# Attention and two expert layers on one core: v's two parts as one stationary operand, halves of the output added on VectorE

**Profile.** How to read it: one execution, slowest core, us unless ns; L and a number is a source line. 1 busy time by engine, 2 the same in 40 slices (tenths; PEclk the granted TensorE clock), 3 DMA queues, 4 the chain that set the end, 5 groups by cost and what they waited for, 6 DMA issues and landing times.

```text
span 801.1 us, 15309 instructions
## 1 busy us (share of the span) xinstructions
PE 729.2 (91%) x4211; PEld 615.0 (77%) x4212; DVE 468.4 (58%) x1149; ACT 388.7 (49%) x830; POOL 241.8 (30%) x248
## 2 busy tenths in 40 slices
PE   3899999999987999999999999879999899989971
PEld 2788888888875788888888877668888788878851
DVE  3878788788854676767676765743512372615124
ACT  3778787888860233423232333253522472626246
POOL 1756666575735212443313111000100100000002
PEclk9999999999999999999999999999999999999995
DMA  6463636455305230101000001774711184434310
GB/s 161 117 151 98 164 92 155 110 141 125 97 9 169 59 119 28 66 27 65 26 13 26 13 27 54 249 253 158 264 54 40 60 292 166 164 126 163 134 40 7
DMA packets 36711, 85.77 MB, mean 107 GB/s; under 512 B 5232, under 2 KB 9328, under 8 KB 36656
## 3 DMA queue, kind: packets, MB, share of 16 engines
q1 hardware_dynamic: 32112, 73.81, 31.4%
q0 software_dynamic: 3680, 9.75, 3.2%
q10 hardware_dynamic: 864, 1.59, 0.6%
HBM read 69.04 MB, written 18.44 MB: 109 GB/s over the span
## 4 chain that ended last, share of the span: by engine, by line
PE 60%; DVE 3%; ACT 3%; issue 2%; ACTq 0%; POOL 0%; DVEq 0%; POOLq 0%
PE ffn_h_ps L1521 13%; PE ffn_h_ps L1553 13%; PE ffn_y_ps L1432 13%; PE ffn_h_ps L1412 11%; PE ffn_ct_ps L1536 2%; PE ffn_g_ps L1447 2%; PE ffn_ct_ps L1421 2%; PE ffn_h_ps L1576 1%; PE ffn_h_ps L1590 1%; PE ffn_h_ps L1491 1%; PE ffn_g_ps L1441 1%; ACT moe_hid L1056 1%; ACT moe_ht_hi L1060 1%; ACT w_hi L1076 1%; DVE w_raw L1151 0%
## 5 line engine op out<-in xcount | busy, mean ns | idle before, releaser
L970 POOL DMA_INDIRECT out<-moe_y,moe_token x27 | 30.2, 1118 | 260.3 <-ACT moe_y L1066 259.8
L1228 DVE TENSOR_TENSOR moe_ht_lo<-ffn_ct_ps,moe_ht_hi 128x1024 fp32r<-128x1024 f32 x27 | 33.0, 1223 | 84.5 <-ACT moe_ht_hi L1060 84.5
L379 DVE TENSOR_REDUCE att_neg_max<-att_s_ps 128x1 f32<-128x512 f32 (+3 forms) x112 | 58.0, 542 | 36.1 <-PE att_s_ps L484 21.2
L298 ACT CAST att_pt_hi<-att_t_ps 128x512 fp32r<-128x512 f32 (+2 forms) x128 | 58.0, 479 | 42.4 <-PE att_t_ps L508 37.3
L386 DVE TENSOR_TENSOR att_pt_lo<-att_t_ps,att_pt_hi 128x512 fp32r<-128x512 f32 (+2 forms) x128 | 66.6, 541 | 1.8 <-ACT att_pt_hi L298 1.4
L1521 PE MATMUL ffn_h_ps<-w_hi,moe_x_hi 128*128 x152 | 62.2, 409 | 4.1 <-DVE w_lo L1238 2.1
L1238 DVE TENSOR_TENSOR w_lo<-w_raw,w_hi 128x1024 f32 x48 | 55.6, 1220 | 17.3 <-ACT w_hi L1076 16.2
L1553 PE MATMUL ffn_h_ps<-w_hi,moe_ht_hi 128*128 x152 | 61.6, 405 | 2.5 <-DVE moe_ht_lo L1228 2.3
L489 PE MATMUL att_s_ps<-att_k_hi,att_q_st 128*128 128x512 f32 (+3 forms) x128 | 50.5, 396 | 12.9 <-DVE att_k_lo L395 12.2
L934 POOL DMA_INDIRECT routed<-ffn_row,ffn_place_u x18 | 18.8, 1046 | 139.7 <-DVE ffn_place_u L1215 123.3
L1056 ACT ACTIVATE moe_hid<-ffn_h_ps 128x1024 f32<-128x1024 f32 x27 | 27.8, 1029 | 68.2 <-PE ffn_h_ps L1521 61.8
(11 more groups left out here) (260 smaller groups left out, 1980.7 us busy)
## 6 DMA issues: line engine op xcount, KB each, us to landing
w_raw<-in_w SPq DMA_DIRECT2D x64, 512.0 KB, 5.5
att_k_raw<-in_kT SPq DMA_DIRECT2D x32, 288.0 KB, 4.5
att_q_raw<-in_qT SPq DMA_DIRECT2D x32, 288.0 KB, 4.3
moe_x_row<-routed SPq DMA_DIRECT2D x25, 258.0 KB, 3.2
routed<-ffn_padding SPq DMA_DIRECT2D x20, 258.0 KB, 5.1
att_v_raw<-in_v SPq DMA_DIRECT2D x32, 160.0 KB, 3.1
att_w_raw<-in_w_in SPq DMA_DIRECT2D x8, 256.0 KB, 4.3
att_w_raw<-in_w_out SPq DMA_DIRECT2D x8, 256.0 KB, 4.2
```

The lines of the kernel that those rows point to most:

```text
L298: done = nc.scalar.copy(dst(pt_hi), src)
L379: done = v.tensor_reduce(neg_max[:, b, c:c + 1], score[u][:, c0:c0 + min(P * (i + 1), SEQ)], AX_X, ALU.max, negate=True)
L1228: v.tensor_tensor(ht_lo[:, :], ht_ps[:, :], ht_hi[:, :].bitcast(F32), ALU.subtract).then_inc(ht_lo_ready, 1)
```

**Timings so far.**

| | before |
|---|---|
| median of three (range) | 805.24 us (804.44 to 806.88) |
| profiled execution's own time | 803.02 us |
| its span in the profile | 801.1 us |
| granted TensorE clock, mean of the span | 0.981 |
| busy over the span | TensorE 91%, VectorE 58%, ScalarE 49%, GpSimd 30% |
| busy in the 30 us from 90 to 120 us | TensorE 28.70, VectorE 24.86, ScalarE 23.61, GpSimd 19.57 us |
| granted clock in that stretch | 1.00 |
| start of GpSimd's cast of v, head 0, in two pairs that follow each other | 91.80 and 105.61 us |
| VectorE subtraction from PSUM, 128x512 and 64x128 | 0.68 and 0.27 us |

**Task.**

```python
def _attn_ref(q, k, v):                      # 4 batches, 8 heads, 576 positions, 64 columns
    scores = scale * np.matmul(q, k.transpose(0, 1, 3, 2))
    mask = block_i >= block_j                # blocks of 64 positions
    scores = np.where(mask, scores, -1000000000.0)
    scores = scores - np.max(scores, axis=-1, keepdims=True)
    attn = np.exp(scores)
    attn = attn / (np.sum(attn, axis=-1, keepdims=True) + 1e-09)
    return np.matmul(attn, v).astype(np.float32)
...
def reference(**kwargs):
...
    x = np.ascontiguousarray(attn_out.transpose(0, 2, 1, 3)).reshape(B * S, H * D)
    x = _moe_ref(x=x, **moe_kwargs)          # x @ w_in, softmax-gated unit, layer norm, @ w_out
    return _moe2_ref(x=x, **moe2_kwargs)     # top-1 of 8 experts: relu(x @ w1) @ w2
```

**Change tried.** The two parts of v lie side by side in one buffer of 128 columns. A product of p_hi with all 128 columns gives v_hi's product in the upper 64 rows of the PSUM bank (0 to 63) and v_lo's in rows 64 to 127; a second product, p_lo with the first 64 columns, adds to rows 0 to 63. In the last group of the bank the order is turned, so that the 128-row product closes the sum. ScalarE copies rows 0 to 63 to xT as before, and VectorE then adds rows 64 to 127 from PSUM to xT: four new operations a pair. The cast of q to fp32r moves from VectorE to GpSimd, ahead of GpSimd's subtraction; only pair 0 keeps it on VectorE. A bank is free after VectorE's addition, and no longer after ScalarE's copy.

```diff
-        v_hi = sb("v_hi", [P, 2, KT, HD], F32R)
-        v_lo = sb("v_lo", [P, 2, KT, HD], F32R)
+        v_st = sb("v_st", [P, 2, KT, 2 * HD], F32R)
...
-            def low_q(i, b):
+            def split_q(i, b):
+                wait_alone(pool, q_in, 32 * (i + 1), walked)
+                g.tensor_copy(q_st[:, b], q_raw[:, :].rearrange("p (h s) -> p h s", h=2)).then_inc(q_high, 1)
                 pool.wait_ge(q_high, i + 1)
                 g.tensor_tensor(q_st[HD:P, b], q_raw[HD:P, :].rearrange("p (h s) -> p h s", h=2),
                                 q_st[HD:P, b].bitcast(F32), ALU.subtract).then_inc(q_split, 1)
...
-                g.tensor_copy(v_hi[:, h], raw).then_inc(v_high, 1)
+                g.tensor_copy(v_st[:, h, :, 0:HD], raw).then_inc(v_high, 1)
                 pool.wait_ge(v_high, 2 * i + h + 1)
-                g.tensor_tensor(v_lo[:, h], raw, v_hi[:, h].bitcast(F32), ALU.subtract).then_inc(v_split[h], 1)
+                g.tensor_tensor(v_st[:, h, :, HD:2 * HD], raw, v_st[:, h, :, 0:HD].bitcast(F32), ALU.subtract).then_inc(v_split[h], 1)
...
+            def sum_lo(h, p):
+                dve.wait_ge(lo_moved, 2 * p + h + 1)
+                x = xT[HD * h:HD * h + HD, bass.ds(p * SEQ, LOW)]
+                v.tensor_tensor(x, o_lo[HD:P, 0:LOW], x, ALU.add).then_inc(lo_copied, 1)
+
+            def sum_hi(h, p):
+                dve.wait_ge(hi_moved, 2 * p + h + 1)
+                x = xT[HD * h:HD * h + HD, bass.ds(p * SEQ + LOW, SEQ - LOW)]
+                v.tensor_tensor(x, o_hi[HD:P, 0:SEQ - LOW], x, ALU.add).then_inc(hi_copied, 1)
...
                 if back:
                     invert(p - 1, 1 - b)
                     low("M1", p - 1, 1 - b)
-                if has(p + 1):
-                    high_q(p + 1, 1 - b)
+                    sum_hi(0, p - 1)
                 row_max("C", p, b)
                 low("L0", p, b)
+                if back:
+                    sum_lo(0, p - 1)
                 row_max("L1", p, b)
                 low("M0", p, b)
                 if has(p + 1):
                     low_k(p + 1, 1 - b)
                 row_max("M1", p, b)
                 low("D", p, b)
+                if back:
+                    sum_hi(1, p - 1)
                 row_max("L0", p + 1, 1 - b)
                 low("C", p, b)
                 if back:
+                    sum_lo(1, p - 1)
                     scale_out(p - 1, 1 - b)
...
             low("M1", LAST, 1)
             invert(LAST, 1)
+            for h in (0, 1):
+                sum_hi(h, LAST)
+                sum_lo(h, LAST)
             scale_out(LAST, 1)
...
             def products(out, h, pieces, first, final):
-                steps = [(x, *s) for x in pieces for s in ((v_hi, pt_hi), (v_hi, pt_lo), (v_lo, pt_hi))]
-                for a, ((j, q0, q1, base), vs, ps) in enumerate(steps):
+                both, high = (2 * HD, pt_hi), (HD, pt_lo)
+                steps = [(x, *s) for x in pieces[:-1] for s in (both, high)]
+                steps += [(pieces[-1], *s) for s in ((high, both) if final else (both, high))]
+                for a, ((j, q0, q1, base), m, ps) in enumerate(steps):
                     k = P if j < 4 else SEQ - 4 * P
-                    done = t.matmul(out[0:HD, q0 - base:q1 - base], vs[0:k, h, j, :],
+                    done = t.matmul(out[0:m, q0 - base:q1 - base], v_st[0:k, h, j, 0:m],
                                     ps[0:k, h, j * PT_STEP + q0:j * PT_STEP + q1],
                                     start=(first and a == 0), stop=(final and a == len(steps) - 1))
```

More of the change, by code:

```diff
@@ L114, in attention @@
         pv_hi = [sem("pv_hi_0"), sem("pv_hi_1")]
+        lo_moved, hi_moved = sem("lo_moved"), sem("hi_moved")
         lo_copied, hi_copied = sem("lo_copied"), sem("hi_copied")
@@ L261, in pair @@
                         pool.wait_ge(v_split[1], p)
-                    low_q(p + 1, 1 - b)
+                    split_q(p + 1, 1 - b)
                     pool.wait_ge(q_split, p + 2)
@@ L302, in copy_lo @@
                 act.wait_ge(pv_lo[h], p + 1)
-                nc.scalar.copy(xT[HD * h:HD * h + HD, bass.ds(p * SEQ, LOW)], o_lo[0:HD, 0:LOW]).then_inc(lo_copied, 1)
+                nc.scalar.copy(xT[HD * h:HD * h + HD, bass.ds(p * SEQ, LOW)], o_lo[0:HD, 0:LOW]).then_inc(lo_moved, 1)
             def copy_hi(h, p):
@@ L307, in copy_hi @@
                 nc.scalar.copy(xT[HD * h:HD * h + HD, bass.ds(p * SEQ + LOW, SEQ - LOW)],
-                               o_hi[0:HD, 0:SEQ - LOW]).then_inc(hi_copied, 1)
+                               o_hi[0:HD, 0:SEQ - LOW]).then_inc(hi_moved, 1)
             def high_k(i, b):
```

**Forecast.** The prediction took TensorE to be the limit in steady attention. 15 pairs x 0.9 us = 13.5 us, less 1.5 us at the stage's end, gave a 12 us gain: 793 us, range 784 to 804.

**Outcome.** The kernel now needs 2.2% more time.

The changed kernel takes 823.76 us (819.62 to 825.40, four runs) against 805.40 us before: 1.0223 of it, 95% interval 1.0185 to 1.0261. It is slower, by 1.9 to 2.6%. The profiled execution took 825.08 us, with a span of 823.3 us and a mean granted clock of 0.965.

A forecast was written before the change was run, and what follows sets the result against it.

The forecast's parts named there:

- 1.6 was estimated: GpSimd's cast of q, 1152 columns: about 1.6 us, from 0.45 us for 320 columns undisturbed.
- the forecast's way to be slower: VectorE stretches GpSimd's cast of q to over 3 us; some 0.3 us a pair lost, 810 us; chance of slower 0.13.
- This step of the prediction: GpSimd's subtraction of q ends near 106.3 us, not 105.4; v is split at about 108.4 in place of 108.0.
- it just fits: VectorE gives up a 0.85 us cast, takes four sums of about 1.8 us: 12.3 us of a 12.9 us pair.
- TensorE as the limit: Steady attention: TensorE bounds the pace, busy 28.70 of 30 us, a pair of heads taking 13.8 us.
- 1.3 us a pair off TensorE: Dropping the v_lo product saves three products of 320 columns, one of 256, one of 192 per head: 1.3 us a pair.
- let 0.9 us through: Gain in steady attention left after TensorE's wait for v: about 0.9 us a pair, 13.5 us over 15 pairs.
- The predicted wait for v: TensorE would want v at about 108.1 us, but GpSimd splits it at about 108.4; about 0.9 us a pair left.
- The end of the stage: End of attention, where the sums stand in line: 1.5 us lost.
- The later stages: The expert stages stay as they are and only start earlier.

**Why the prediction was wrong.**

The change was forecast to win 12 us (793 us, range 784 to 804) and cost 18.4 us. A pair of heads is timed here from one of VectorE's maxima of the scores of unit D to the next. Part A runs from the start of that maximum to the end of VectorE's subtraction of k (the low part of the next pair's k), part B from there to the next maximum of D. The runs, put together (medians in steady attention; the kernels without full sums leave v's low part out of the output, and only tell what a part costs):

| kernel | A | B | pair | median of runs |
|---|---|---|---|---|
| before | 6.60 | 7.20 | 13.80 | 805.4 us |
| two products, no sums, q cast on VectorE | 6.43 | 6.78 | 13.20 | 796.9 us |
| before, q cast on GpSimd | 7.21 | 7.20 | 14.41 | 814.8 us |
| two products, no sums, q cast on GpSimd | 7.20 | 6.78 | 13.98 | 810.9 us |
| the same with sums of 16 columns | 7.21 | 7.23 | 14.44 | 817.4 us |
| the whole change | 7.21 | 7.55 | 14.77 | 823.8 us |
| the whole change, q cast back on VectorE | 8.07 | 7.55 | 15.63 | 835.5 us |

**Main cause.** A pair is paced by a ring: VectorE's work from the maximum of D on, then TensorE's work that waits for VectorE's subtractions, then the next maximum of D. Two of the three parts of the change lie on this ring, and together they cost more than the products win. Starting from the products alone (13.20 us), the cast of q on GpSimd adds 0.78 us, all in A, and the sums on VectorE add 0.79 us, all in B; the products themselves take off 0.60 us. The balance is 0.97 us a pair, 13.4 us over the 14 pairs of the traces. The split between the two depends on the order in which they are added. With the cast left on VectorE the sums alone add 2.43 us (13.20 to 15.63), and moving the cast then gives 0.86 us back. So beside the sums the move was the better choice, but with the cast in either place (15.63 or 14.77 us) the sums cost more than the products win.

**The cast of q.** On GpSimd it took 1.15 us, where 1.6 was estimated, and VectorE did not stretch it to over 3 us, which was the forecast's way to be slower. The harm came by another way: VectorE's subtraction of k ends 1.21 to 1.23 us after GpSimd's subtraction of q, whether it began 5.0 or 5.4 us after the maximum of D. GpSimd's subtraction ends 0.8 us later for the cast, so A is 7.20 or 7.21 us in all four kernels with the cast on GpSimd and the subtraction of k in its old place, with sums or without. This step of the prediction failed outright. It had seen that GpSimd's subtraction would end later (106.3 in place of 105.4 us) and counted it only against v. It had weighed what VectorE does to GpSimd's casts (1.45 against 0.45 us for the same cast of v) and put what GpSimd does to VectorE at nothing; that was worth 0.78 us a pair. With the cast of q moved and nothing else the kernel took 814.8 us against 805.8. The Trainium skill, "SBUF — State Buffer", section "Who interferes with whom", says that a VectorE instruction with two inputs in SBUF contends with a GpSimd instruction that reads SBUF. The same page of the Trainium skill, section "Summary: rules for kernel authors", says that of two such instructions the second one to issue blocks until the first has finished. The traces agree, but for some 0.13 us (1.22 us from GpSimd's end, where the subtraction alone takes 1.35): both of these subtractions have two inputs in SBUF, and a subtraction of k that took 1.35 us alone took 1.83 us in the changed kernel, 2.17 us there without the sums and 3.10 us in the changed kernel for the k of its second pair of heads, by how long GpSimd had still to run.

**The sums.** That each takes 0.43 to 0.49 us was right (forecast: about 1.8 us for four). To add up VectorE's work to 12.3 us, set it against a pair of 12.9 us and say that it just fits was the wrong step. VectorE's idle time before the maximum of D (1.32 us before, 1.03 us after) is no room. In it TensorE does the part of the ring that can only start when VectorE has subtracted the low part of the probabilities: of unit D before (5.6 us up to the next maximum), of unit C after (4.0 us). Work put on VectorE in its own part of the ring is added, whatever its busy share. It is not added where VectorE would have waited: the two sums in A were free with the cast on GpSimd, since GpSimd set A then. Of the sums in B only the one ahead of the maximum of L0 lies on the ring, 0.49 us of work that costs 0.77 us, since neighbours that overlapped at their ends now stand apart. With sums of 16 columns, 0.18 us each, 0.45 us of it stayed: 0.32 us by the sum itself, 0.12 us by a later start of the subtraction of C, whose cause was not tried.

**TensorE as the limit.** The prediction took 1.3 us a pair off TensorE and let 0.9 us through (less a wait of 0.3 us its own figures give 1.0). Both were too large. The value products of a pair took 4.23 us in place of 5.23, counted from the first of each group to the next other matmul, so 1.0 us less. With the products alone changed a pair was 0.60 us shorter and the kernel took 796.9 us against 805.8. A busy share of 96% was read as the limit, and it was an engine with 4% of waits in a ring with VectorE: with the products alone its wait for VectorE's subtraction of D grew from 0.31 to 0.61 us a pair.

**Banks that come free later** cost nothing here, although one of TensorE's two longest waits in a steady pair is for them (0.75 us, on the first sum): with the cast on GpSimd A is the same 7.2 us with this wait and without it.

**v from GpSimd.** The predicted wait for v (a pair of 12.9 us) never came to be tested: VectorE's part ended later.

**Start and end.** The changed kernel is 3.8 us late at the first inversion of the row sums. There TensorE idled 2.3 us while the subtraction of k took 3.10 us, and the granted clock was 0.50 from 25 to 35 us, where it had been 1.00 before. How much of the 3.8 us is the change's is open. The kernel with the products alone had a clock of 0.65 from 25 to 30 us with nearly the same idle stretches of TensorE as the kernel before, and was 2.6 us late. The whole change with the cast back on VectorE kept a clock of 1.00 there and was not late. The end of the stage cost 1.5 us, as forecast, but part of it by the half clock (0.68 from 255 to 260 us). The later stages, forecast to stay as they are, account for another 3.3 us between the two traces, which were not followed.

**What to carry to other kernels.**

Before adding work to an engine with idle time, follow the wait that ends the idle time: if the engine that releases it was itself released by the first one, the idle time is part of a ring and holds no room. Moving an operation from VectorE to GpSimd can win nothing if VectorE has an operation with two SBUF inputs close behind a GpSimd operation that reads SBUF: here alone it cost 0.61 us a pair. Look at when GpSimd's operation ends, and at what else would be met or delayed before moving the two apart: putting VectorE's later by one maximum made the kernel slower still (852.3 us). Measure the parts of a compound change alone: here one part was worth 1.3% (though it can't stand without the sums) and the other two turned it into a loss of 2.2%.

**What the runs showed of the hardware.**

- VectorE's subtraction of two SBUF operands of 128x1152 ends 1.21 to 1.23 us after a GpSimd subtraction that it meets: 101.11 after 99.89 in the changed kernel, 108.78 after 107.57 there without sums, 97.41 after 96.19 in the kernel before with the cast moved, and 104.55 after 103.33 us with the subtraction of k put later, where it met GpSimd's subtraction of v. It ends 1.35 us after its own start when it meets none. VectorE's sums with one input in PSUM were not lengthened beside the same GpSimd operations (0.49 us for 320 columns and 0.42 or 0.43 us for 256 in every pair).
- A GpSimd cast that starts while VectorE's subtraction of k runs is lengthened in its turn: 1.27 to 1.47 in place of 0.45 us for 128x320, 1.71 to 1.75 in place of 0.61 us for 128x512.
- A short VectorE operation, with a wait for ScalarE ahead of it, put between two that overlapped cost more than its record: 0.32 us for one of 0.18 us.
- Idle stretches of TensorE of 1.7 us, one a pair, with the subtraction of k put later, went with a granted clock of 0.84 in steady attention (levels of 1.2 and 2.4 GHz in turn), and one of 2.3 us in the changed kernel was followed by ten microseconds at 1.2 GHz. An idle stretch of 2.5 us in the kernel before was not followed by any, while one of 2.5 us in the kernel with the products alone was followed by granted clocks of 0.65 and 0.67 in the two stretches of 5 us from 25 us on.
